# Weight transfers ahead of stores, gathered rows ahead of mark products, nested branches and stores by tile in an attention and mixture-of-experts kernel

**Profiler page.** How to read it: one execution, slowest core, us unless ns; L and a number is a source line. 1 busy time by engine, 2 the same in 40 slices (tenths; PEclk the granted TensorE clock), 3 DMA queues, 4 the chain that set the end, 5 groups by cost and what they waited for, 6 DMA issues and landing times.

```text
span 956.2 us, 16674 instructions
## 1 busy us (share of the span) xinstructions
PE 918.4 (96%) x5139; PEld 760.7 (80%) x5140; DVE 442.5 (46%) x868; ACT 363.6 (38%) x795; POOL 504.3 (53%) x633
## 2 busy tenths in 40 slices
PE   5999999999999999799999999998899999999997
PEld 4888888878776788688888888887688878887886
DVE  5777888878886535422222222222443332423222
ACT  3777777787766122112222212221222222222221
POOL 5666777777761669969929191968881000000000
PEclk9999999999999999999999999999999999999999
DMA  9431432532202458686735243336332010001001
GB/s 206 145 63 44 83 74 56 150 86 46 47 10 81 142 180 281 229 270 242 235 124 174 88 161 104 137 140 217 104 97 55 22 45 23 23 1 45 0 1 45
DMA packets 102292, 102.19 MB, mean 107 GB/s; under 512 B 69712, under 2 KB 69712, under 8 KB 101712
## 3 DMA queue, kind: packets, MB, share of 16 engines
q1 hardware_dynamic: 90400, 73.27, 25.9%
q0 software_dynamic: 4480, 14.68, 5.2%
q10 hardware_dynamic: 7344, 13.37, 4.0%
HBM read 78.50 MB, written 22.81 MB: 106 GB/s over the span
## 4 chain that ended last, share of the span: by engine, by line
PE 85%; POOL 5%; DVE 3%; issue 2%; ACT 1%; DMA 1%; ACTq 0%; POOLq 0%; DVEq 0%; SPq 0%
PE sc_ps L1337 7%; PE o_ps L1385 7%; PE pt_ps L1374 6%; PE d_ps L1640 5%; PE d_ps L1641 5%; PE d_ps L1642 5%; PE h_ps L1460 4%; PE g_ps L1617 4%; PE h_ps L1462 4%; PE g_ps L1619 4%; PE g_ps L1618 4%; PE h_ps L1461 4%; PE y_ps L1499 4%; PE y_ps L1501 4%; PE y_ps L1500 4%; POOL w L590 3%
## 5 line engine op out<-in xcount | busy, mean ns | idle before, releaser
L590 POOL TENSOR_TENSOR w<-w_raw,w 128x1024 fp32r<-128x1024 f32 x72 | 172.5, 2396 | 6.0
L1106 DVE TENSOR_TENSOR ht_lo<-ht_ps,ht_hi 128x512 fp32r<-128x512 f32 x56 | 36.2, 687 | 218.1 <-ACT ht_hi L827 218.1
L504 POOL TENSOR_SCALAR w<-w_raw 128x1024 fp32r<-128x1024 f32 (+1 forms) x88 | 87.5, 994 | 83.2 <-PE y_ps L1501 67.8
L744 ACT ACTIVATE probs<-sc_ps,stats 128x768 f32<-128x768 f32 x96 | 95.4, 994 | 19.4 <-DVE stats L928 18.8
L1460 PE MATMUL h_ps<-w,xt_hi 128*128 (+1 forms) x224 | 90.4, 404 | 5.5 <-POOL w L590 3.5
L926 DVE TENSOR_REDUCE one_max<-sc_ps 128x1 f32<-128x768 f32 x96 | 91.9, 958 | 6.8 <-PE sc_ps L1337 3.9
L1499 PE MATMUL y_ps<-w,ht_hi 128*128 (+1 forms) x224 | 88.7, 396 | 2.6 <-DVE ht_lo L1106 2.5
L1374 PE MATMUL pt_ps<-ident,probs 128*128 128x128 f32 x576 | 87.9, 275 | 2.2 <-DVE turned_p L954 1.2
L832 ACT ACTIVATE y_sb<-y_ps 128x512 f32<-128x512 f32 x28 | 16.8, 598 | 192.3 <-PE y_ps L1501 192.3
L1500 PE MATMUL y_ps<-w,ht_hi 128*128 (+1 forms) x224 | 88.5, 395 | 0.0
L1501 PE MATMUL y_ps<-w,ht_lo 128*128 (+1 forms) x224 | 88.4, 395 | 0.0
(11 more groups left out here) (242 smaller groups left out, 1829.6 us busy)
## 6 DMA issues: line engine op xcount, KB each, us to landing
w_raw<-in_moe_w SPq DMA_DIRECT2D x32, 1024.0 KB, 5.2
y_slots<-y_sb ACTq DMA_DIRECT2D x28, 256.0 KB, 2.0
x_slots<-x_sb SPq DMA_DIRECT2D x27, 256.0 KB, 3.7
k_in<-in_k SPq DMA_DIRECT2D x32, 192.0 KB, 3.2
q_in<-in_q SPq DMA_DIRECT2D x32, 192.0 KB, 3.8
xg<-x_slots ACTq DMA_DIRECT2D x23, 256.0 KB, 3.2
w_raw<-in_moe_w_in SPq DMA_DIRECT2D x4, 1024.0 KB, 4.7
w_raw<-in_moe_w_out SPq DMA_DIRECT2D x4, 1024.0 KB, 5.4
```

The lines of the kernel that those rows point to most:

```text
L590: G.tensor_tensor(lo, src, hi.bitcast(F32), ALU.subtract).then_inc(w_sem, 1)
```

**Timings so far.**

| what | us |
|---|---|
| median of three runs | 958.71 |
| the profiled execution: its time, its span | 957.97, 956.2 |
| TensorE busy | 918.4 (96%) |
| GpSimd busy | 504.3 (53%) |
| eight transposes of h (L1487), at 387.59 us behind a wait, and at 405.07 us | 1.71, 0.87 |
| four transposes of x (L1450), at 389.30 us, and at 405.94 us | 0.83, 0.44 |
| one product (L1461, L1462) at 386.74 us, and one at 386.02 us | 0.43, 0.23 |
| from the transposes of h of one tile to those of the next (417.29 to 429.54) | 12.2 |
| four mark products (L1585, L1588): the first two sets, the last two | 2.08 and 1.48, 0.93 and 0.91 |
| start of the first product of the dense layer (L1617) | 683.23 |
| at a group boundary (777.98 us): VectorE's two copies of sums (L1274) | 1.29 |
| the last product starts; the last four stores (L494) are issued from 951.72 us | 950.49; over 2.11 |

**Computes.**

```python
x = attention(q, k, v, proj)                 # (1536, 512)
noisy = x @ w_gate + log1p(exp(x @ w_noise)) * noise
top2, top2_w = two best experts of each token, softmax of their logits
for e in range(8):
    h = maximum(x[mask] @ w1[e], 0)
    out[mask] += top2_w[mask] * (h @ w2[e])
h = out @ w_in
return (h - tanh(h)) @ w_out
```

**Change tried.** SyncE sends weight pieces 6 and 7 ahead of the first two stores of gathered rows. VectorE makes each set of marks one tile earlier. The branches of tiles 28 to 31 lie one in the other, so that a skipped tile skips all behind it. ScalarE no longer loads the number of tiles nor waits for it. Into d_ps go the sums of the gathered rows first, and the mark products behind them, and VectorE combines all four tiles first. TensorE signals each tile of the last sums of a group (d_done), so that a tile can be copied and stored before the others are complete.

```diff
...
         softexp_sem, soft_sem, both_sem, rank_sem = sem("noise_exp"), sem("noise_scale"), sem("choices_made"), sem("ranks_made")
         gap_sem, gapexp_sem, chain, routed = sem("gap_made"), sem("gap_exp"), sem("route_chain"), sem("routed")
         warmed = sem("idle_turns_done")
+        d_done = sem("sums_of_tile_done")
         rows_first, first_hot, first_listed, gap_set = sem("first_rows_stored"), sem("first_lanes_marked"), sem("first_list_made"), sem("gap_set")
         rows_stored, lanes_sem, hot_sem, token_sem = sem("x_rows_stored"), sem("lanes_marked"), sem("tiles_marked"), sem("slot_tokens_summed")
         staged = [sem(f"x_staged{i}") for i in range(STAGES)]
...
             last = SLOT_TILES - 1
             sure = (MIN_TILES - 4) // 2
             for t in range(1, EARLY + 1):
-                step(t, t % 2, t // 2, None)
+                step(t, t % 2, t // 2, None, None)
             if first_tail:
                 first_tail()
             with eng.Fori((EARLY + 1) // 2, sure) as it:
                 for u in range(2):
-                    step(2 * it + u, u, it, None)
+                    step(2 * it + u, u, it, None, None)
             if second_tail:
                 second_tail()
             end = eng.value_load(ends_i[0:1, E - 1:E], min_val=MIN_TILES, max_val=SLOT_TILES)
             with eng.Fori(sure, (last - 3) // 2) as it:
                 for u in range(2):
-                    step(2 * it + u, u, it, end)
-            for t in range(2 * ((last - 3) // 2), SLOT_TILES):
-                step(t, t % 2, t // 2, end)
+                    step(2 * it + u, u, it, end, end)
+            with ExitStack() as rest:
+                for t in range(2 * ((last - 3) // 2), SLOT_TILES):
+                    rest.enter_context(has_tokens(eng, t, end))
+                    step(t, t % 2, t // 2, None, end)
 
         def over_groups(group):
 
...
 
         def copy_sums(eng, half, gr, copy):
 
-            eng.wait_ge(d_sem, FFC * gr + FFC)
             after(eng, stored, 16 * GROUP * gr)
             for j in range(half * GROUP // 2, (half + 1) * GROUP // 2):
+                if j < GROUP - 1:
+                    eng.wait_ge(d_done, (GROUP - 1) * gr + j + 1)
+                else:
+                    eng.wait_ge(d_sem, FFC * gr + FFC)
                 copy(o_out[:, j, :], d_ps[:, j, :]).then_inc(d_copied[half], 1)
 
         def gathered_after(blk, part):
...
             sp.wait_ge(o_turned, PAIRS)
             for n in range(4, 8):
                 load_piece(n)
-                if n == 5:
-                    store_slots(*gathered_after(1, 0))
+            store_slots(*gathered_after(1, 0))
             for blk in range(2, E + 2):
                 load_piece(4 * blk)
                 load_piece(4 * blk + 1)
...
             relu_first(1, 1)
             act.wait_ge(routed, 2)
 
-            def step(t, par, half, end):
-                with has_tokens(act, t, end):
+            def step(t, par, half, own, end):
+                with has_tokens(act, t, own):
                     if within(t + 1):
                         with has_tokens(act, t + 1, end):
                             relu_first(t + 1, 1 - par)
...
             over_tiles(act, step)
 
 
-            end = act.value_load(ends_i[0:1, E - 1:E], min_val=MIN_TILES, max_val=SLOT_TILES)
-            act.wait_ge(y_sem, end)
             act.wait_ge(tail_sem, 2)
             for b in range(2):
                 A.activation(xt_hi[:, b, :], y_ps[:, b, :], ACT.Copy, scale=tail_gate[:, b:b + 1]).then_inc(tail_hi_sem, 1)
...
 
             relu_second(1, 1)
 
-            def step(t, par, half, end):
-                with has_tokens(dve, t, end):
+            def step(t, par, half, own, end):
+                with has_tokens(dve, t, own):
                     for j in range(2):
                         ht_low(t, j)
                     if within(t + 2):
...
                     if within(t + 1):
                         with has_tokens(dve, t + 1, end):
                             relu_second(t + 1, 1 - par)
-                if isinstance(t, int) and 2 <= t < GROUP + 2:
-                    mark_tail(t - 2)
+                if isinstance(t, int) and 1 <= t < GROUP + 1:
+                    mark_tail(t - 1)
 
             def mark_tail(j):
 
...
                 V.tensor_tensor(x2_part(gr, 1, j), x2t_ps[:].rearrange("p (c q) -> p c q", q=P), x2_part(gr, 0, j).bitcast(F32),
                                 ALU.subtract).then_inc(x2lo_sem, 1)
 
-            combine(0, 0)
-            combine(0, 1)
+            for j in range(GROUP):
+                combine(0, j)
             for b in range(2):
                 dve.wait_ge(tail_hi_sem, b + 1)
                 V.scalar_tensor_tensor(xt_lo[:, b, :], y_ps[:, b, :], tail_gate[:, b:b + 1], xt_hi[:, b, :].bitcast(F32),
                                        ALU.mult, ALU.subtract).then_inc(tail_lo_sem, 1)
-            combine(0, 2)
-            combine(0, 3)
             for c in range(DC):
                 dve.wait_ge(x2hi_sem, c + 1)
                 V.tensor_tensor(x2_part(0, 1)[:, c, :], d_ps[:, c, :], x2_part(0, 0)[:, c, :].bitcast(F32), ALU.subtract).then_inc(x2lo_sem, 1)
...
             first_a(1, 1, e)
             first_b(1, 1, e)
 
-            def step(t, par, half, end):
+            def step(t, par, half, own, end):
                 e = expert_of(t)
                 e_next = expert_of(t + 1) if within(t + 1) else None
-                with has_tokens(pe, t, end):
+                with has_tokens(pe, t, own):
                     if within(t + 1):
                         with has_tokens(pe, t + 1, end):
                             first_a(t + 1, 1 - par, e_next)
...
             over_tiles(pe, step, lambda: turn_tail(0), lambda: turn_tail(1))
 
 
+            for j in range(GROUP):
+                pe.wait_ge(x2_sem, j + 1)
+                for c in range(DC):
+                    T.matmul(d_ps[:, c, j * P:(j + 1) * P], first_got(j, 0)[:, c * P:(c + 1) * P], ident[:], start=j == 0, stop=False)
             for b in range(2):
                 pe.wait_ge(tail_hi_sem, b + 1)
                 for c in range(DC):
-                    T.matmul(d_ps[:, c, :], xt_hi[:, b, c * P:(c + 1) * P], tail_hot[:, b, :], start=b == 0, stop=False)
+                    T.matmul(d_ps[:, c, :], xt_hi[:, b, c * P:(c + 1) * P], tail_hot[:, b, :], start=False, stop=False)
                 pe.wait_ge(tail_lo_sem, b + 1)
                 for c in range(DC):
-                    T.matmul(d_ps[:, c, :], xt_lo[:, b, c * P:(c + 1) * P], tail_hot[:, b, :], start=False, stop=False)
-            for j in range(GROUP):
-                pe.wait_ge(x2_sem, j + 1)
-                for c in range(DC):
-                    last = T.matmul(d_ps[:, c, j * P:(j + 1) * P], first_got(j, 0)[:, c * P:(c + 1) * P], ident[:], start=False, stop=j == GROUP - 1)
-                    if j == GROUP - 1:
+                    last = T.matmul(d_ps[:, c, :], xt_lo[:, b, c * P:(c + 1) * P], tail_hot[:, b, :], start=False, stop=b == 1)
+                    if b == 1:
                         last.then_inc(x2t_sem, 1)
 
             def turn_x2(gr, j):
...
                         T.matmul(d_ps[:, j, :], g_hi[:, f % 2, cols], wh, start=f == 0, stop=False)
                         T.matmul(d_ps[:, j, :], g_hi[:, f % 2, cols], wl, start=False, stop=False)
                         last = T.matmul(d_ps[:, j, :], g_lo[:, f % 2, cols], wh, start=False, stop=f == FFC - 1)
+                        if f == FFC - 1 and j < GROUP - 1:
+                            last.then_inc(d_done, 1)
                     last.then_inc(d_sem, 1)
                     if more and tile_after(f) is not None:
                         turn_x2(gr + 1, tile_after(f))
```

**Predicted.** TensorE is busy 96% of the span, so only its waits and the low clock after them can be won. Terms 5.1 + 1.4 + 4.7 + 1.2 + 1.5 = 13.9 us give 944.8 us, range 941.5 to 950.0 us.

**Outcome.** The kernel now needs 1.5% less time.

The changed kernel takes 943.49 us (median of four runs, 943.09 to 944.47), and the kernel before, run beside it, 958.25 us (957.73 to 958.75): a ratio of 0.9848 with a 95% interval of 0.9831 to 0.9865, so 14.8 us faster. The span of the profiled execution went from 956.2 to 942.1 us, 14.1 us less.

What follows compares the result with a forecast made beforehand.

Steps and rivals of the forecast that it cites:

- the weight order: Early tiles: weight transfer ahead of two slot stores removes TensorE's 3.5 us split wait and slow clock behind it, 5.1 us.
- the marks: Early tiles: VectorE finishes the last mark one tile sooner, so TensorE's wait of 1.4 us goes.
- the step to the dense layer: Before the first dense product: gathered-row sums fill TensorE's wait, ScalarE starts earlier, mark products at full clock; 4.7 us.
- TensorE's own branch: Step to the dense layer: nothing hides this branch any more, perhaps 0.5 us taken off 5.2 us.
- Boundaries: Two group boundaries: VectorE copies one tile ahead, 0.6 us of each 0.9 us wait goes; 1.2 us.
- end: Kernel end: one store follows the last product instead of four, whose issues take 2.11 us; saves 1.5 us.
- The feared delay of tile 5: Gathered-row stores queue behind 2 MB of weights; TensorE waits 12.2 us for tile 5's rows; slower overall given 0.02.

**Why the prediction was right, and where its terms were off.**

The measured time, 943.49 us, is 14.8 us below the kernel before (958.25 us); the prediction was 944.8 us from a sum of 13.9 us. The time and the direction were right. The largest term, the weight order, was right in mechanism and size; the marks and the step to the dense layer, with TensorE's own branch in it, were not, and that the sum held so well is luck: their errors cancelled.

**Main cause: the weight order.** Before, GpSimd, which splits weights for TensorE, idled 8.78 us until the seventh weight piece landed, because its transfer was queued behind two stores that wait for gathers. GpSimd did not rest after that, and 34 us later TensorE waited 3.5 us for a split. The prediction was that this wait and the slow products behind it go, 5.1 us. With the two transfers put back behind the stores, and all else as changed, the stretch of the two tiles around that wait was 5.4 us longer (30.37 against 24.95), GpSimd idled 8.81 us and TensorE waited 3.5 us again; the kernel took 951.54 us, 8.1 us more by the ratios (0.9933 against 0.9848), since 2.0 us more were lost at the start of the dense layer. With the new order as the only change to the old kernel it took 951.78 us against 958.24. So this one move makes 6.5 to 8.1 of the 14.8 us.

**The marks: mis-sized.** The prediction counted VectorE's last mark at TensorE's wait for it, 1.4 us. The same two tiles took 33.87 us before and 24.95 us after, 8.92 us less; beside the 5.4 us of the weight order 3.5 us are left. The step that failed was to read the wait alone: in the row behind it, before the change, TensorE stood another 1.70 us in issue (idle, with nothing in the profile that it waited for), the entry of the loop over tiles, in which its queue loads two expert numbers. With the wait gone nothing of that remained: the same loads ran under earlier products, and TensorE was busy all the time. With the marks a tile later in the changed kernel the wait was 0.26 us only, but it was followed by 1.49 us of issue and by products at a granted clock of 0.55; the stretch was 3.8 us longer. Yet with the weight order alone in the old kernel the late mark came 1.4 us ahead of TensorE, the wait was not there, and the two tiles took 25.38 us: 8.5 of the 8.9 us came without the earlier marks. The two parts are therefore not independent, which the prediction did not consider, and 5.4 and 3.5 us are one way of sharing out what they give together. The same mark operation of VectorE took 0.42 us in the one run, beside GpSimd's gathers, and 2.58 us in the other, beside a split; the earlier marks take this race away.

**The step to the dense layer: 2.7 us instead of 4.7.** The prediction let TensorE's products that sum gathered rows fill its wait of 3.5 us for ScalarE, and took VectorE's sums, which these products read, as ready. The products did fill it, and all mark products ran at the full clock. But VectorE's third and fourth sums took 2.75 and 2.72 us instead of 0.75, as GpSimd split weights at the same time, and TensorE waited 2.3 us for the last one. With that split moved behind the sums all four took 0.75 us, the stretch from ScalarE's copy of the last tile to the first dense product went from 10.39 to 7.82 us (13.12 before the change), and the kernel took 941.91 us. These 2.6 us are what the prediction missed, and a little more: without the contention the term would have been 5.3 us (13.12 - 7.82). In the old kernel these two sums ran while GpSimd stood waiting for them; the new order moved them into its splits. The page "SBUF — State Buffer" of the Trainium skill says, under "Who interferes with whom", that VectorE and GpSimd share one pair of ports as an exclusive lock. By that rule a sum of two SBUF operands begun during a split stands still until the split ends, and the trace agrees: the 2.75 us sum began 0.24 us after a split operation of 2.44 us and ended 0.55 us after it, the 2.71 us sum 0.23 us after one of 2.39 us and ended 0.55 us after it.

**TensorE's own branches: the sign was wrong.** The prediction took 0.5 us off because nothing would hide TensorE's branch any more. With one branch over the nested tiles no gap is seen: the branch takes 3.75 us of TensorE's queue, and it ends 0.95 us before the first sum product starts, under products issued earlier. With the four branches side by side this way was 7.7 us long in the queue, TensorE stood 4.41 us and then ran at the low clock, and the kernel took 946.22 us. That stretch was 15.34 us there, but the tiles before it were 1.6 us shorter, as TensorE kept its full clock in the last one; with both counted the branches cost 3.4 us and left nothing of the 2.7 us (0.6 us more than before the change). So without the nesting this part of the change would have gained nothing; before the change TensorE's queue came out of the same four branches at 673.2 us, 0.3 us before ScalarE's row was ready (673.5 us), so its wait of 3.5 us for ScalarE hid a way of its own that was nearly as long. Putting the old product order back, with the branches nested, cost 1.6 us of the stretch.

**Boundaries right, end near.** Copying tile by tile was to save 1.2 us at the two group boundaries: TensorE's waits there fell from 1.9 to 0.7 us and the stretch by 1.13 us. At the end 1.5 us was expected, with one store behind the last product, and 1.90 us came, but with two stores behind it: when the last product ends (938.5 us) two stores have been issued (937.55 and 938.25 us) and two have not (938.98 and 939.58 us). Before, all four were issued from 1.2 us after the last product's start on.

The feared delay of tile 5, its rows behind 2 MB of weights, did not come: from 371.6 to 396.6 us TensorE was busy all 25.00 of 25.00 us.

The terms measured are 5.4 + 3.5 + 2.7 + 1.1 + 1.9 = 14.6 us; the first tiles came 0.6 us later in the profiled execution, which leaves the 14.1 us of the span (rounding aside). Two errors of about 2 us, the marks one way and the step to the dense layer the other, cancelled.

**What to carry to other kernels.**

Look for the first idle time of a helper engine that later stays busy without a break: the wait that it causes can stand far behind it, here 34 us, and is removed by issuing its transfer when the buffer is free and not behind a store that waits for something else. Before work is moved into a wait, look what the other engines do at that time: here VectorE's elementwise sums cost 0.75 us beside GpSimd's gathers and 2.7 us beside its splits. Price a wait in front of a loop or a row of skipped branches with what stands behind it in the trace, down to the loads and branches of the engine's queue, and nest branches that are skipped together.

**What the runs showed of the hardware.**

- A wait of 0.26 us in front of a loop was followed by 1.49 us of issue and nine products at about half speed (0.43 us apart instead of 0.23), and one of 1.38 us by 1.70 us of issue and products at full clock (granted clock 1.00 from 399 to 405 us of the kernel before). Without a wait at this place the issue was 0.19 us in the old kernel with the new weight order, and none in the changed kernel.
- The clock behind a pause is not a function of the pause alone. Behind the same wait of 2.5 us ahead of the last tile's second product the granted clock was 0.56 in the kernel before (662.6 to 666.4 us), and 1.00 in two runs, the changed kernel with its branches side by side and the old kernel with the new weight order, whose tiles up to ScalarE's last copy took 1.6 us less for it (263.6 against 265.2 us). Both runs were made on another chip than the other four experiments, so the chip may be the reason. The page "TensorE: Matmul & The Clock Gate" of the Trainium skill says, under "What's actually happening", that the throttled state is the default and activity releases it; both levels are seen here, and which one follows a pause of this length was not settled.
- Passing four skipped tiles one by one took 7.7 us of TensorE's queue, with seven loads of expert numbers, and left the engine idle for 4.4 us; one branch over all of them took 3.75 us of the queue and left no idle time, as it ran under products issued before. ScalarE passed the same four branches, which have no loads there, in 0.45 us more than one.
